# From attention to the first expert product: identity transposes in TensorE's rests, a shorter logits step, an earlier slot list, x split by halves

### Which function is being tuned?

```python
# q, k, v: (4, 12, 448, 64)
q_n, k_n = (rmsnorm(q, g_q), rmsnorm(k, g_k))
scores = scale * np.matmul(q_n, k_n.transpose(0, 1, 3, 2))
attn = softmax(scores)                       # with 1e-9 in the denominator
x = np.matmul(attn, v)                       # -> (1792, 768) rows

# 8 experts, w1: (8, 768, 1024), w2: (8, 1024, 768)
logits = xn @ en.T / tau                     # xn, en: rows divided by their norm
expert_idx = np.argmax(logits, axis=1)
h = np.maximum(x[mask] @ w1[e], 0.0)         # mask: the rows of expert e
out[mask] = gate_w[mask, None] * (h @ w2[e])

# dense layer, w_in: (768, 2048), w_out: (2048, 768)
h = x @ w_in
out = np.maximum(0.01 * h, h) @ w_out
```

### Which lines change?

- TensorE runs transposes of the identity into PSUM that nobody reads: 10 behind attention's last product, 12 ahead of the first ranking product, 32 ahead of the products that make the slot list, 18 ahead of those of the second list, and 10 ahead of the first gathered rows.
- VectorE sums the logits of the first 11 heads of each batch one head earlier and adds the last head's by itself. The last batch's logits are stored at the start of the expert block, with a semaphore of their own that the first gather waits for.
- VectorE writes the slot list before the steps of the second ranking, not behind them.
- The first item's rows are split in two halves of three chunks, and the first product waits for the first half only.

```diff
@@ -116,7 +116,7 @@
                 sp.wait_ge(s_xc, n + 1)
                 b, h = n // H, n % H
                 sp.dma_start(x_dest[:, :, b, h * D:(h + 1) * D], x_tok[:, :, n, 0:D]).then_inc(s_x_out, 16)
-                if h == H - 1:
+                if h == H - 1 and b < B - 1:
                     sp.wait_ge(s_lg, b + 1)
                     sp.dma_start(x_dest[:, :, b, H * D:H * D + E], rt["logits"][:, :, :].rearrange("p (t b) e -> p t b e", t=T)[:, :, b, :]).then_inc(s_x_out, 16)
 
...
@@ -341,7 +341,7 @@
                         last = pe.transpose(ps_ux[:, h * E:(h + 1) * E], emb_n[:, h, :, :].rearrange("e a d -> e (a d)"), ident[0:E, 0:E])
                     last.then_inc(s_te, 1)
 
-            for m in range(-3, N + 1):
+            for m in range(-3, N):
                 if 0 <= m + 1 < N:
                     scores(m + 1, (m + 1) % 2, 1)
                 if 0 <= m < N:
...
@@ -363,6 +363,8 @@
                     transpose_q(m + 3, (m + 3) % 2)
                 if 0 <= m < N:
                     values(m, m % 2, 1)
+            outputs(N - 1, (N - 1) % 2)
+            keep_running(pe, 10, ps_tr[:, 0:P], ident)
 
         @block.scalar
         def _(act):
...
@@ -485,12 +487,15 @@
 
             def batch_logits(n, u):
 
-                if n % H != H - 1:
-                    return
-                b = n // H
-                dve.wait_ge(s_xc, n + 1)
-                dve.tensor_reduce(rt["logits"][:, :, :].rearrange("p (t b) e -> p t b e", t=T)[:, :, b, :],
-                                  x_tok[:, :, b * H:(b + 1) * H, D:X].rearrange("p t h e -> p t e h"), AX.X, ALU.add).then_inc(s_lg, 1)
+                b, h = n // H, n % H
+                total = rt["logits"][:, :, :].rearrange("p (t b) e -> p t b e", t=T)[:, :, b, :]
+                if h == H - 2:
+                    dve.wait_ge(s_xc, n + 1)
+                    dve.tensor_reduce(total, x_tok[:, :, b * H:n + 1, D:X].rearrange("p t h e -> p t e h"), AX.X, ALU.add).then_inc(s_most, 1)
+                if h == H - 1:
+                    dve.wait_ge(s_xc, n + 1)
+                    dve.wait_ge(s_most, b + 1)
+                    dve.tensor_tensor(total, total, x_tok[:, :, n, D:X], ALU.add).then_inc(s_lg, 1)
 
             def prepare(n, u):
 
...
@@ -554,6 +559,13 @@
             dve.wait_ge(s_lg, B)
 
 
+def keep_running(pe, count, out, ident):
+
+
+    for _ in range(count):
+        pe.transpose(out, ident[:, :], ident[:, :])
+
+
 def constants(nc, ctx):
 
     ident = ctx.enter_context(nc.sbuf_tensor("ident", [P, P], F32))
...
@@ -710,6 +722,9 @@
                     sp.wait_ge(s_xt, items - 1)
                 sp.dma_start(y_tile[j], y_rows[j * P:(j + 1) * P, 0:DM]).then_inc(s_yg[j], 16)
 
+            b = N // R // T - 1
+            sp.dma_start(x_rows.rearrange("(b p t) d -> p t b d", t=T, p=R)[:, :, b, DM:X],
+                         rt["logits"][:, :, :].rearrange("p (t b) e -> p t b e", t=T)[:, :, b, :]).then_inc(s_logits_out, 16)
             sp.wait_ge(s_done, 2)
             load1(1)
             for i in range(1, items):
...
@@ -728,6 +743,7 @@
                     pool.wait_ge(s_xt, n - 1)
                 if n == 0:
                     pool.wait_ge(s_x_out, stored)
+                    pool.wait_ge(s_logits_out, 16)
                     pool.wait_ge(s_slots, 1)
                 pool.sem_inc(s_gathers, 1)
                 pool.indirect_dma_start(out=x_g[u][:, :], out_offset=None, in_=x_rows,
...
@@ -777,7 +793,10 @@
 
         @block.tensor
         def _(pe):
+            spare = ps_x[:, 1, 0:P]
+
             def rank():
+                keep_running(pe, 12, spare, consts["ident"])
                 pe.wait_ge(s_hot, 1)
                 all_hot = hot[:, :, :].rearrange("p j e -> p (j e)")
                 pe.matmul(ps_counts, all_hot, rt["ones"][:, :], start=True, stop=True).then_inc(s_cnt, 1)
...
@@ -787,15 +806,18 @@
                 pe.matmul(ps_rank, counts[:, :], rt["tiles_before"][:, :, :].rearrange("p j e -> p (j e)"), start=False, stop=True).then_inc(s_rank, 1)
 
             def place():
+                keep_running(pe, 32, spare, consts["ident"])
                 for j in range(J):
                     if j % T == 0:
                         pe.wait_ge(s_place, j // T + 2)
                     last = pe.matmul(ps_slot, in_lane[j], in_item[:, j, :], start=j == 0, stop=j == J - 1)
                 last.then_inc(s_put, 1)
+                keep_running(pe, 18, spare, consts["ident"])
                 pe.wait_ge(s_place2, 1)
                 for j in range(J):
                     last = pe.matmul(ps_ranked, in_lane[j], in_item_ranked[:, j, :], start=j == 0, stop=j == J - 1)
                 last.then_inc(s_put2, 1)
+                keep_running(pe, 10, spare, consts["ident"])
 
             def transpose_x(n, u):
                 pe.wait_ge(s_xg[u], uses(n, u))
...
@@ -804,16 +826,22 @@
                     pe.wait_ge(s_xlo, n)
                 for c in range(C1):
                     last = pe.transpose(ps_x[:, c // 3, (c % 3) * P:(c % 3 + 1) * P], x_g[u][:, c * P:(c + 1) * P], consts["ident"][:, :])
+                    if n == 0 and c == 2:
+                        last.then_inc(s_x0, 1)
                 last.then_inc(s_xt, 1)
 
             def product1(n, first, last_c):
                 s = n
-                if first == 0:
+                if n == 0:
+                    pe.wait_ge(s_x0, 3)
+                if first == 0 and n > 0:
                     pe.wait_ge(s_xhi, n + 1)
                     pe.wait_ge(s_xlo, n + 1)
-                    if n > 0:
-                        pe.wait_ge(s_relu, n * 2)
+                    pe.wait_ge(s_relu, n * 2)
                 for c in range(first, last_c):
+                    if n == 0 and c == 3:
+                        pe.wait_ge(s_xhi, 1)
+                        pe.wait_ge(s_xlo, 1)
                     pe.wait_ge(s_w1hi, s * C1 + c + 1)
                     if c in pool1(s):
                         pe.wait_ge(s_w1plo, by_pool(pool1, s, c))
...
@@ -915,6 +943,13 @@
             def hi2(i, c):
                 hi(i, c, w2_raw, w2_hi, s_w2_in, C2, s_2, s_w2hi)
 
+            def x_hi_first():
+
+                act.wait_ge(s_x0, 1)
+                act.copy(xT_hi[:, 0:3, :], ps_x[:, 0, 0:3 * P].rearrange("p (c r) -> p c r", c=3)).then_inc(s_x0, 1)
+                act.wait_ge(s_xt, 1)
+                act.copy(xT_hi[:, 3:6, :], ps_x[:, 1, 0:3 * P].rearrange("p (c r) -> p c r", c=3)).then_inc(s_xhi, 1)
+
             def x_hi(n):
                 act.wait_ge(s_xt, n + 1)
                 if n > 0:
...
@@ -977,7 +1012,7 @@
                 hi1(0, c)
             for c in range(C2):
                 hi2(0, c)
-            x_hi(0)
+            x_hi_first()
             for n in range(items):
                 body(n, n % 2)
             for c in range(C2 // 2, C2):
...
@@ -1048,11 +1083,14 @@
                     dve.tensor_tensor(a[0:R, k % 2 * T:(k % 2 + 1) * T, :], rt["lane_index"][:, :].unsqueeze(1).to_broadcast([R, T, P]),
                                       p_lane[:, k * T:(k + 1) * T].unsqueeze(2).to_broadcast([R, T, P]), ALU.is_equal).then_inc(s_place, 1)
 
-            def ranks():
+            def rank_starts():
 
                 dve.tensor_tensor(passed[:, :, :], rt["ahead"][:, :, :], ps_tot.unsqueeze(1).to_broadcast([R, E, E]), ALU.mult).then_inc(s_base, 1)
                 dve.wait_ge(s_base, 1)
                 dve.tensor_reduce(base[:, :], passed[:, :, :], AX.X, ALU.add).then_inc(s_base, 1)
+
+            def ranks():
+
                 dve.wait_ge(s_base, 2)
                 dve.scalar_tensor_tensor(p_wide, ps_rank.rearrange("p (j e) -> p j e", e=E), 1.0, base[:, :].unsqueeze(1).to_broadcast([R, J, E]),
                                          ALU.add, ALU.add).then_inc(s_base, 1)
...
@@ -1068,6 +1106,9 @@
 
                 dve.wait_ge(s_put, 1)
                 dve.scalar_tensor_tensor(slot_in[:, :], ps_slot[:, 0:items], -1.0, rt["zeros"][:, :], ALU.add, ALU.max).then_inc(s_slots, 1)
+
+            def ids_of_slots():
+
                 dve.scalar_tensor_tensor(slot_id[:, :], ps_slot[:, 0:items], -1.0, rt["zeros"][:, :], ALU.add, ALU.max).then_inc(s_ids, 1)
 
             def ranks_of_slots():
...
@@ -1111,6 +1152,14 @@
                     dve.wait_ge(s_2, (i - 1) * C2 + c + 1)
                 dve.tensor_tensor(w2_lo[:, c, :], w2_raw[:, c, :], w2_hi[:, c, :].bitcast(F32), ALU.subtract).then_inc(s_w2lo, 1)
 
+            def x_lo_first():
+                dve.wait_ge(s_x0, 2)
+                dve.tensor_tensor(xT_lo[:, 0:3, :], ps_x[:, 0, 0:3 * P].rearrange("p (c r) -> p c r", c=3),
+                                  xT_hi[:, 0:3, :].bitcast(F32), ALU.subtract).then_inc(s_x0, 1)
+                dve.wait_ge(s_xhi, 1)
+                dve.tensor_tensor(xT_lo[:, 3:6, :], ps_x[:, 1, 0:3 * P].rearrange("p (c r) -> p c r", c=3),
+                                  xT_hi[:, 3:6, :].bitcast(F32), ALU.subtract).then_inc(s_xlo, 1)
+
             def x_lo(n):
```

(16 more changed lines are left out.)

### What did one profiled run look like?

The page is one execution under the profiler, slowest core; times in us unless marked ns, Lnnn a source line. Parts: engine busy times, 40 slices in busy tenths (PEclk is TensorE's granted clock), DMA queues, the critical chain, the costliest instruction groups (busy, mean ns, idle before and its releaser), DMA issues. The chain is left out here.

```text
span 1237.5 us, 21285 instructions
## 1 busy us (share of the span) xinstructions
PE 1186.6 (96%) x7086; PEld 1070.5 (87%) x7086; DVE 883.6 (71%) x1125; ACT 745.2 (60%) x1387; POOL 593.9 (48%) x639
## 2 busy tenths in 40 slices
PE   4999999999779999999999999999999999999997
PEld 3888888888558999999999988999999999999987
DVE  4999999999668999999999995455442245552222
ACT  4999999999646877787787763333331222221222
POOL 7898888888266667767766752222000010000010
PEclk9999999999969999999999999999999999999999
DMA  2244333321113644664364143433544321113343
GB/s 68 61 134 118 104 102 109 87 76 46 31 39 128 243 154 154 230 256 154 137 247 154 40 137 104 118 104 102 166 127 129 107 99 51 52 52 102 102 154 103
DMA packets 101755, 144.76 MB, mean 117 GB/s; under 512 B 32136, under 2 KB 72840, under 8 KB 101648
## 3 DMA queue, kind: packets, MB, share of 16 engines
q1 hardware_dynamic: 96048, 115.72, 30.1%
q0 software_dynamic: 5600, 27.68, 6.8%
HBM read 205.83 MB, written 19.34 MB: 182 GB/s over the span
## 5 line engine op out<-in xcount | busy, mean ns | idle before, releaser
L910 ACT CAST w_hi<-w_raw 128x768 fp32r<-128x768 f32 (+1 forms) x294 | 249.3, 930 | 17.2 <-DMA w_raw<-moe_w_in 11.7
L1104 DVE TENSOR_TENSOR w_lo<-w_raw,w_hi 128x1024 fp32r<-128x1024 f32 x82 | 181.4, 2248 | 1.4 <-ACT w_hi L910 1.3
L750 POOL TENSOR_TENSOR w_lo<-w_raw,w_hi 128x1024 fp32r<-128x1024 f32 x44 | 112.0, 2550 | 97.6 <-ACT w_hi L910 97.6
L1112 DVE TENSOR_TENSOR w_lo<-w_raw,w_hi 128x768 fp32r<-128x768 f32 x126 | 138.5, 1162 | 0.0
L1454 ACT ACTIVATE small_h<-ps_f 128x448 f32<-128x448 f32 x64 | 34.9, 546 | 163.6 <-PE ps_f L1324 163.6
L403 ACT ACTIVATE probs<-ps_s,neg_max 112x448 f32<-112x448 f32 x192 | 123.0, 651 | 0.2 <-DVE neg_max L458 0.2
L1542 DVE TENSOR_TENSOR g_sb<-ps_f,small_h 128x448 f32<-128x448 f32 x64 | 40.0, 625 | 112.6 <-ACT small_h L1454 112.6
L458 DVE TENSOR_REDUCE neg_max<-ps_s 112x2 f32<-112x896 f32 x96 | 104.3, 1086 | 22.4 <-PE ps_s L286 22.4
L1420 POOL DMA_INDIRECT out_rows<-y_sb,out_index x9 | 9.4, 1046 | 229.0 <-ACT o_sb L1479 178.6
L855 PE MATMUL ps_y<-w_hi,hT_hi 128*128 128x384 f32 x336 | 116.7, 347 | 1.2 <-issue 1.2
L757 POOL TENSOR_TENSOR w_lo<-w_raw,w_hi 128x768 fp32r<-128x768 f32 x42 | 107.1, 2555 | 21.9 <-ACT w_hi L910 19.0
(11 more groups left out here) (232 smaller groups left out, 3344.3 us busy)
## 6 DMA issues: line engine op xcount, KB each, us to landing
w_raw<-moe_w_in SPq DMA_DIRECT2D x80, 1536.0 KB
out_raw<-moe_w_out_in SPq DMA_DIRECT2D x64, 384.0 KB, 3.1
in_raw<-moe_w_in_in SPq DMA_DIRECT2D x32, 384.0 KB, 4.2
qk_raw<-q_in SPq DMA_DIRECT2D x48, 112.0 KB, 2.1
qk_raw<-k_in SPq DMA_DIRECT2D x48, 112.0 KB, 2.2
v_raw<-v_in SPq DMA_DIRECT2D x48, 112.0 KB, 2.0
x_rows<-x_tok SPq DMA_DIRECT2D x48, 112.0 KB, 2.6
w_raw<-moe_w_in SPq DMA_DIRECT2D x6, 512.0 KB, 3.8
```

Of the source, the lines that this page charges most:

```text
L750: pool.tensor_tensor(w1_lo[:, c, :], w1_raw[:, c, :], w1_hi[:, c, :].bitcast(F32), ALU.subtract).then_inc(s_w1plo, 1)
L910: act.copy(out[:, c, :], raw[:, c, :]).then_inc(s_hi, 1)
L1104: dve.tensor_tensor(w1_lo[:, c, :], w1_raw[:, c, :], w1_hi[:, c, :].bitcast(F32), ALU.subtract).then_inc(s_w1lo, 1)
L1112: dve.tensor_tensor(w2_lo[:, c, :], w2_raw[:, c, :], w2_hi[:, c, :].bitcast(F32), ALU.subtract).then_inc(s_w2lo, 1)
```

### What were the times without the change?

| what | us |
| --- | --- |
| median of 3 runs | 1237.57 |
| profiled execution, its own time | 1239.49 |
| its span in the profile | 1237.5 |
| TensorE busy | 1186.6 (96%) |
| VectorE busy | 883.6 (71%) |
| ScalarE busy | 745.2 (60%) |
| GpSimd busy | 593.9 (48%) |
| last matmul of attention (L332) ends | 332.74 |
| VectorE's last logits reduction (L492): start, duration | 333.28, 0.83 |
| first step of the choice of experts (L1000) starts | 335.39 |
| ScalarE's first weight cast (L910) starts | 336.26 |
| slot list (L1070) starts | 347.01 |
| first product's last matmul ends | 366.09 |

### Faster or slower?

The kernel needs nearly the same time, 0.23% less.

The changed kernel takes 1234.74 us (median of 10 runs, 1234.26 to 1238.2), the kernel before 1238.29 us in the same comparison (10 runs, 1236.12 to 1239.38). The ratio is 0.9977, with a 95% interval of 0.9969 to 0.9985: 2.85 us faster by the ratio, 3.55 by the medians. The change was faster by over 0.2%, just; the interval reaches from 0.15 to 0.31%. Four executions of 2222 to 5537 us, three of the kernel before and one of a kernel of the experiments, count in no median or ratio here.

A forecast was written before the change was run, and what follows sets the result against it. The prediction took one chain between 333 and 366 us to set the first product's start, with TensorE binding later stages; 1.8 us (earlier start) + 1.4 us (clock) = 3.2 us gave 1234.4 us, range 1231.6 to 1237.4.

The forecast's parts named there:

- The start of the first product: First term, between 333 and 366 us: the first product starts near 354.1 instead of 355.88, 1.8 us gained.
- The logits step: Last logits before the barrier: falls from 0.83 us to an estimated 0.2, so VectorE's chain starts about 0.5 earlier.
- The slot list: List ahead of the gather: comes near 345.1 instead of 347.01, with the products ahead of it at full clock.
- The gather: Gather of the first rows, behind GpSimd's four low parts: goes from 348.11 to about 346.8; rows land near 351.1.
- VectorE then bound the start: Before the first product: VectorE's weight work moves by only 0.4 to 0.5 us; the low part's first half is ready at 354.0.
- the second term: Clock during the first product: kept full, 1.7 to 2.3 us more are gained; counted as 1.4 us because a rest remains.
- The rest of 1.94 us ahead of the product: Rest of some 2 us between transposes and first product; a rest of 1.89 preceded a slow matmul at the second item.
- the 30 matmuls from which I took the pace: Part of the first product at 0.99 clock: 30 matmuls in 6.50 us; 36 at that pace take 7.8 against 10.1.
- Later stages are bound by TensorE, so a gain reaches the end undiminished: Stages after the first product: bound by TensorE, so a gain at its start was taken to reach the end whole.
- The way to end slower: Clock falls at the barrier, filling transposes run at half speed, first rows' transposes held up 2 to 3 us: 1240.2 us.

### Why was the prediction right, and which step of it missed?

The forecast was 1234.4 us; measured were 1234.74 us. The total was right by luck in part: of its two terms, 1.8 us for an earlier start of the first product and 1.4 us for a product at full clock, the first came and the second did not, and a gain of 1.3 to 1.9 us that the forecast did not know of, in the last stage, took its place.

**Main cause.** Of the four parts of the change, the 82 identity transposes on TensorE carry most of the gain. Without them the kernel took 1237.48 us, 2.7 us more than the changed kernel's 1234.74 (1.6 us by the ratios to the kernel before). They work in two ways. About 1.3 us come from nothing but their number: with 82 small transposes at the very start of TensorE's stream and no other edit, the kernel before fell from 1238.81 to 1237.52 us, by a wait of 1.53 us in the last stage that was gone, while the stretch that the change is about stayed at 37.5 us. The rest comes from their place in TensorE's rests, by way of the clock: the changed kernel with its 82 transposes moved to the start took 1236.80 us, with them in the rests 1234.74. That is 2.1 us by medians, 1.6 in the traces up to the second product (36.89 against 35.27) and 1.1 by the ratios, whose intervals overlap, as the two were timed beside different runs of the kernel before. The remaining three parts (shorter logits step, list first, rows in halves) are worth about 0.7 us of time, 1237.52 against 1236.80. At the start of the first product they do as much as the transposes: 23.09 us after attention's last write before the change, 22.29 with the three parts alone, 22.02 with the transposes alone, 21.02 with both. The transposes alone gave no gain clear of noise: median 1236.55 us, but three of nine runs above 1240.5, ratio 0.9997 (0.9984 to 1.0011).

**The start of the first product: right.** The forecast was 1.8 us earlier. Counted from VectorE's last write of attention's output (x_tok), it went from 23.09 to 21.02 us, 2.07 earlier. The steps came as described:
- The logits step fell from 0.83 to 0.19 us (forecast 0.2), and the choice of experts began 0.87 us sooner rather than 0.5. The slot list came 2.06 us sooner (forecast 1.9).
- The gather, held by GpSimd's four low parts, went out 0.16 us after GpSimd was free and came 1.55 us sooner (forecast 1.3).
- VectorE then bound the start, as forecast: it reached the low part 0.6 us sooner, had no more wait of 0.90 us for the high part, and needed 0.55 us for half instead of 0.96 for all. Making the split whole again put the start back by 0.45 us.
- The forecast did not see that the list, put ahead of the second ranking, makes VectorE wait for TensorE: 1.50 us without the transposes, 0.55 with them. Without the transposes the list still came 0.86 us sooner than before; what its new place is worth by itself was not tested.

**The clock during the first product: wrong.** The step that failed is the second term, in which I counted 1.4 us for a product that keeps its clock. In the changed kernel's trace the clock, 1.00 up to 353.8, stood at 0.50 from 353.9 to 357.2 us, and the product, from its first matmul to its last, took 9.70 us against 9.82: 0.1 us gained. The rest of 1.94 us ahead of the product was left in place, and I had named it as a risk; with the transposes alone a rest of 1.93 us stood there too, and the product kept full clock in that trace. The most to be had was also smaller than I said: the 30 matmuls from which I took the pace include a group of transposes, and at full clock the product took 8.03 and 8.06 us in the two traces that have it, so 1.8 us less than 9.82, not up to 2.3. The clock did help, but one stage earlier, where it was at 1.00 from 334 to 343.7 us against 0.59 before: there it brought the slot list forward by 1.2 us (13.36 without the transposes, 12.16 with them).

**"Later stages are bound by TensorE, so a gain reaches the end undiminished": half right.** The 2.19 us gained up to the second product did reach the end, but the rest of the kernel was also 1.92 us shorter in the traces, 1.53 of them a single wait on a load that landed late. A kernel in which TensorE is busy 96% of the time on average still has waits on DMA, and one of them changed.

**The way to end slower: seen.** The forecast's strongest adverse case was that transposes at half clock hold up the first rows. In the changed kernel's trace the transposes did run at half clock from 343.6 to 347.0 us, but the first rows were held up by 0.2 us at most (4.50 us from gather to transposes, 4.30 before). With 14 more transposes ahead of the first product it did occur: in one execution of 1236.1 us the clock stayed at 0.50 from 345.6 to 355.8 us, the first rows' transposes began 1.87 us later than in the changed kernel and the first product 2.66 us later, 1.5 us of it for the 14. It ran at full clock afterwards, and at the second product 1.02 us were left of that. The same kernel's median was 1233.00 us, so filling the rest that the change left open is worth 1.7 us of median; that it does so by the clock is argued from the mean granted clock of its five faster runs (0.995 to 0.998, the changed kernel's ten 0.991 to 0.995), as none of the five was traced.

**What stays open.** Nine of ten runs of the changed kernel lie within 2.6 us, the tenth at 1238.2; with the transposes alone, three of nine runs take 1240.6 us and more, near the 1240.2 that I had forecast for transposes at half clock, with a mean granted clock of 0.989 against 0.993 to 0.998 in the others. No trace of such a run exists, so their cause isn't known. That the instruction packet holds one DMA engine up is argued from the traces (it lies inside the burst with the wait, and outside or at its end without); shown is only that 82 instructions more on TensorE, placed where they cost nothing, take the wait away, in one trace of each kernel. In one trace without the wait the packet starts 4.5 us behind the issue of the load and in the kernel before 3.3 us behind it, so the whole argument hangs on a little over 1 us.

### What carries over to other kernels?

Work that only fills an engine's rests changes two things, the clock and the position of every later instruction; a control that adds the same number of instructions where they cost nothing tells them apart (here 1.3 us and 1.1 to 2.1 us). Fill a rest only with what can run twice as long without holding up the next real step, as the fill itself may run at half clock. A step moved ahead of another can open a wait that the other had covered: look for what stood in that time.

### What did the runs show of the hardware?

- The granted clock fell and rose differently in different executions with nearly the same work. After rests of 1.9 us the first product fell to 0.50 within 0.8 us of its start in the changed kernel and stayed at 1.00 in the kernel before with the transposes alone; in the trace of the kernel with 14 transposes more it stayed at 0.50 for 9.8 us of unbroken transposes and small matmuls, and in the kernel before for 7.3 us, from 343.4 to 350.7, in which TensorE was busy for 7.16. In the changed kernel, which ran such work from 343.6 us on at 0.50, it was back at 1.00 at 347.0. The page "TensorE: Matmul & The Clock Gate" of the Trainium skill, section on the HAM clock gate, says that the number of slow matmuls of one kernel varies from run to run. No kernel was traced twice here, but the timed runs agree: the mean granted clock of the changed kernel went from 0.991 to 0.995 in ten runs.
- Instruction packets of 16 KB (59 packets, 0.97 MB in the whole kernel) come over queue 8 every 23 us in the mean between 740 and 1200 us (20 packets, 12 to 28 us apart), and 82 transposes more move them: in the last stage the one at 1183 before lies at 1189 with the 82 at the start. The page "Runtime: NRT & Kernel Launch" of the Trainium skill, section "Instruction fetch mechanics", says that engines refill their instruction memory in blocks of 16 KiB and that the cost is mostly hidden. The size agrees with the packets of this trace. If the argument on the late load holds, the cost was not hidden here: 1.5 us of TensorE's time.
